# Recurrent attention with two feed-forward layers in float32: k and r of units 12 to 23 transposed by VectorE from blocks of 32x32 words instead of by TensorE

### What does this kernel compute?

```python
def _attn_ref(r, k, v, w, u):
    for t in range(S):
        kt, vt, rt = (k[:, :, t], v[:, :, t], r[:, :, t])
        cur = np.einsum('bhd,bhe->bhde', u[None] * kt, vt)
        y[:, :, t] = np.einsum('bhd,bhde->bhe', rt, state + cur)
        state = w[None, :, :, None] * state + np.einsum('bhd,bhe->bhde', kt, vt)

def _moe_ref(x, w_in, w_out):      # 3072 tokens, 384 -> 2048 -> 384
    r = np.maximum(x @ w_in, 0.0)
    return (r * r) @ w_out

def _moe2_ref(x, w_a, w_b, w_out): # 384 -> 1536 -> 384
    return ((x @ w_a) * (x @ w_b)) @ w_out
```

### What was edited?

For units 12 to 23 (`FLIPPED`), TensorE's turns are left out. k and r of these units are still loaded into `rkv` as before (GpSimd reads them there), and are loaded a second time, into the memory of `stage` (made larger, and now called `stage_words`), in blocks of 32 tokens by 32 words, so placed that transposing each 32x32 block on its own gives the layout of `kT` and `rT`. That takes 32 transfers for a pair (`load_blocks`), half of 32x8x32 words and half of 32x8x16. VectorE transposes all blocks of k with one instruction and those of r with another, and multiplies both in place with the tables (`flip`). A flip stands in the step of the old turn, ahead of `square`.

The block loads of pair e + 6 stand in SyncE's list behind `load_half(e + 4)`. Those of units 12 to 15 wait for the last weight split of layer 1 and for GpSimd's memsets of the unused words, the others until the flips of the units that had the place are done. Layer 2's first three weight tiles use the same memory, so their nine loads move from the start of block 1 to behind the last repack, and wait for all flips. The two waits of `turn_k` (y_made, state_made) stand ahead of the unit's `mix_state`.

```diff
+    FLIPPED = 12
+    B32 = 32
+    BLOCK_LOADS = 16 * 2 * 16
@@
-            beside[LATER if i in later else TURN][start + turns[i]] = e
+            beside[FLIP if e >= FLIPPED else LATER if i in later else TURN][start + turns[i]] = e
@@
-        stage = sb("stage", [P, STAGES, W2])
+        stage_words = sb("stage", [P, 2 * 4 * BT])
+        stage = stage_words[:, 0:STAGES * W2].rearrange("p (i w) -> p i w", i=STAGES)
@@
+        blocks_of_half = lambda e, x: stage_words[:, (2 * (e // 2 % 2) + x) * 2 * BT:(2 * (e // 2 % 2) + x + 1) * 2 * BT]
+        blocks_of = lambda e, x: blocks_of_half(e, x)[:, e % 2 * BT:(e % 2 + 1) * BT]
@@
+        def load_blocks(eng, e):
+            t0 = e // UNITS * P + e // 2 % 2 * T
+            for x, source in ((1, k), (0, r)):
+                to = blocks_of_half(e, x).rearrange("p (c i b d) -> p c i b d", i=2, b=2, d=B32)
+                for q in range(2):
+                    for part in range(2):
+                        rows, n = slice(q * HP + part * B32, q * HP + (part + 1) * B32), (B32, D - B32)[part]
+                        for i in range(2):
+                            for b in range(2):
+                                eng.dma_start(to[rows, :, i, b, 0:n],
+                                              source[2 * i:2 * i + 2, q ^ i::2, t0 + b * B32:t0 + (b + 1) * B32,
+                                                     part * B32:part * B32 + n].rearrange("p g t d -> t (p g) d"))\
+                                    .then_inc(blocks_loaded[e // 2 % 2], 16)
@@ SyncE
+            def blocks_free(e):
+                if e < FLIPPED + 4:
+                    after_split(sp, N1 - 1)
+                    sp.wait_ge(rest_zeroed, 1)
+                else:
+                    sp.wait_ge(k_flipped, e - 2 - FLIPPED)
+                    sp.wait_ge(r_flipped, e - 2 - FLIPPED)
@@
-                if n == 1:
-                    for i in range(N1, N1 + STAGES):
-                        load_weights(sp, i)
                 if n < LAST:
                     for e in range((n + 1) * UNITS, (n + 2) * UNITS, 2):
                         repack(sp, e)
                         if e + UNITS < ALL:
                             load_half(e + UNITS)
+                        if FLIPPED <= e + UNITS + 2 < ALL:
+                            blocks_free(e + UNITS + 2)
+                            load_blocks(sp, e + UNITS + 2)
+                if n == LAST - 1:
+                    sp.wait_ge(k_flipped, ALL - FLIPPED)
+                    sp.wait_ge(r_flipped, ALL - FLIPPED)
+                    for i in range(N1, N1 + STAGES):
+                        load_weights(sp, i)
@@ GpSimd, behind decay(3)
+            nc.gpsimd.memset(stage[:, 0, W1:W2 - P], 0.0)
+            nc.gpsimd.memset(stage[:, 1, W1:W2], 0.0)
+            nc.gpsimd.memset(stage_words[:, STAGES * W2:], 0.0).then_inc(rest_zeroed, 1)
@@ TensorE, mix_state
+                if e >= FLIPPED:
+                    pe.wait_ge(y_made, e)
+                    pe.wait_ge(state_made, kept(e))
@@ VectorE
+            def flip(e):
+                dve.wait_ge(blocks_loaded[e // 2 % 2], BLOCK_LOADS * ((e - FLIPPED) // UNITS + 1))
+                dve.wait_ge(scored, e)
+                dve.wait_ge(state_read, e - 3)
+                flat = lambda x: x.rearrange("p g t -> p (g t)")
+                nc.vector.transpose(flat(kT[:, :, :]), blocks_of(e, 1)).then_inc(k_flipped, 1)
+                nc.vector.transpose(flat(rT[:, e % 2, :, :]), blocks_of(e, 0)).then_inc(r_flipped, 1)
+                dve.wait_ge(k_flipped, e - FLIPPED + 1)
+                nc.vector.tensor_tensor(kT[0:PR], kT[0:PR], table_of(pow_down), ALU.mult).then_inc(k_scaled, 1)
+                dve.wait_ge(r_flipped, e - FLIPPED + 1)
+                nc.vector.tensor_tensor(rT[0:PR, e % 2, :, :], rT[0:PR, e % 2, :, :], table_of(pow_up), ALU.mult)\
+                    .then_inc(r_scaled, 1)
@@ VectorE, layer1
+                    s = n * N1 + f
+                    if s in beside[FLIP]:
+                        flip(beside[FLIP][s])
                     if ahead:
                         square(*ahead)
-                    s = n * N1 + f
+                    if s in beside[FLIP]:
+                        sum_diagonal(beside[FLIP][s])
```

More of the change, by code:

```diff
@@ L59, in attention_ffn_kernel @@
     assert LATE_SIZE >= LATE * TILE2 and (N2 - LATE) * TILE2 <= N1 * 2 * W1
-    TURN, LATER, SCORE, MIX, SPLIT = range(5)
-    beside = [{} for _ in range(5)]
+    TURN, LATER, FLIP, SCORE, MIX, SPLIT = range(6)
+    beside = [{} for _ in range(6)]
     def place(m, turns, later, mixes, splits):
@@ L195, in attention_ffn_kernel @@
         rows_set, masks_made, choice_made = sem("rows_set"), sem("masks_made"), sem("choice_made")
-        pads_zeroed = sem("pads_zeroed")
+        pads_zeroed, rest_zeroed = sem("pads_zeroed"), sem("rest_zeroed")
         table_step, tables_made = sem("table_step"), sem("tables_made")
@@ L203, in attention_ffn_kernel @@
         k_turned, r_turned = sem("k_turned"), sem("r_turned")
+        blocks_loaded = [sem(f"blocks_loaded{i}") for i in range(2)]
+        k_flipped, r_flipped = sem("k_flipped"), sem("r_flipped")
         k_scaled, r_scaled = sem("k_scaled"), sem("r_scaled")
```

### What did one profiled run look like?

How to read it: one execution, slowest core, us unless ns; L and a number is a source line. 1 busy time by engine, 2 the same in 40 slices (tenths; PEclk the granted TensorE clock), 3 DMA queues, 4 the chain that set the end, 5 groups by cost and what they waited for, 6 DMA issues and landing times.

```text
span 932.3 us, 16459 instructions
## 1 busy us (share of the span) xinstructions
PE 920.0 (99%) x7079; PEld 787.4 (84%) x7079; DVE 365.9 (39%) x566; ACT 286.3 (31%) x501; POOL 119.1 (13%) x124
## 2 busy tenths in 40 slices
PE   7999999999999999999999999999999999999997
PEld 6788888888888888888888888888888888888886
DVE  7677545444444444434653222322222222222222
ACT  3434332333232233334552212222222222222211
POOL 7255322223222221000000000000000000000000
PEclk9999999999999999999999999999999999999999
DMA  9946352403224031004330002002002002000001
GB/s 165 167 96 136 69 151 29 69 35 69 43 62 69 4 67 52 1 19 144 101 120 1 1 1 68 1 1 68 1 1 68 1 1 68 1 1 21 14 1 34
DMA packets 106167, 47.08 MB, mean 51 GB/s; under 512 B 78317, under 2 KB 104558, under 8 KB 106094
## 3 DMA queue, kind: packets, MB, share of 16 engines
q1 hardware_dynamic: 99200, 41.11, 19.6%
q10 hardware_dynamic: 6894, 4.92, 2.3%
HBM read 32.25 MB, written 9.44 MB: 45 GB/s over the span
## 4 chain that ended last, share of the span: by engine, by line
PE 96%; SPq 2%; DVE 0%; DMA 0%; issue 0%; ACT 0%; ACTq 0%
PE banks L769 11%; PE banks L771 11%; PE banks L770 11%; PE banks L655 8%; PE banks L656 7%; PE banks L659 7%; PE banks L639 7%; PE banks L641 7%; PE banks L640 7%; PE banks L783 5%; PE banks L787 5%; PE banks L784 5%; PE banks L518 2%; PE banks L564 1%; PE banks L577 1%; PE banks L548 1%
## 5 line engine op out<-in xcount | busy, mean ns | idle before, releaser
L1167 DVE TENSOR_TENSOR g_raw<-banks,g_raw 128x512 f32<-128x512 f32 x72 | 49.8, 692 | 277.1 <-PE banks L771 277.1
L769 PE MATMUL banks<-xT,weights 128*128 128x512 f32 x360 | 140.2, 389 | 0.0
L770 PE MATMUL banks<-xT,weights 128*128 128x512 f32 x360 | 140.0, 389 | 0.0
L771 PE MATMUL banks<-xT,weights 128*128 128x512 f32 x360 | 140.0, 389 | 0.0
L1076 DVE TENSOR_TENSOR g_lo<-banks,g_hi 128x512 fp32r<-128x512 f32 x96 | 66.4, 692 | 126.9 <-ACT g_hi L828 126.9
L655 PE MATMUL banks<-g_hi,weights 128*128 128x512 f32 x288 | 116.2, 403 | 0.0
L639 PE MATMUL banks<-xT,weights 128*128 128x512 f32 x288 | 112.6, 391 | 1.2 <-DVE g_lo L1076 0.9
L656 PE MATMUL banks<-g_hi,weights 128*128 128x512 f32 x288 | 112.3, 390 | 0.0
L641 PE MATMUL banks<-xT,weights 128*128 128x512 f32 x288 | 112.2, 389 | 0.0
L640 PE MATMUL banks<-xT,weights 128*128 128x512 f32 x288 | 112.1, 389 | 0.0
L828 ACT ACTIVATE g_hi<-banks 128x512 fp32r<-128x512 f32 x96 | 57.5, 599 | 153.4 <-PE banks L659 146.2
(11 more groups left out here) (118 smaller groups left out, 1240.0 us busy)
## 6 DMA issues: line engine op xcount, KB each, us to landing
rkv<-in_v SPq DMA_DIRECT2D x24, 192.0 KB, 4.4
x_dram<-x SPq DMA_DIRECT2D x6, 768.0 KB, 3.6
xT<-x_dram SPq DMA_DIRECT2D x6, 768.0 KB, 5.7
result<-x SPq DMA_DIRECT2D x20, 192.0 KB, 3.0
xT<-y_pad SPq DMA_DIRECT2D x22, 144.0 KB, 2.8
stage<-in_moe_w_out SPq DMA_DIRECT2D x16, 192.0 KB, 3.2
rkv<-in_k SPq DMA_DIRECT2D x12, 192.0 KB, 3.6
rkv<-in_k SPq DMA_DIRECT2D x24, 96.0 KB, 3.6
```

The costliest lines, as they stand in the source:

```text
L769: nc.tensor.matmul(dst, hi, xT[:, q, HI, kt, :], start=(kt == 0), stop=False)
L770: nc.tensor.matmul(dst, hi, xT[:, q, LO, kt, :], start=False, stop=False)
L771: last = nc.tensor.matmul(dst, lo, xT[:, q, HI, kt, :], start=False, stop=(kt == KT - 1))
```

### How fast was the old version?

| | |
|---|---|
| median of 3 runs | 934.81 us (934.31 to 935.14) |
| profiled execution, its own time | 934.05 us |
| its span, first to last instruction | 932.3 us |
| TensorE busy | 920.0 us, 99% of the span |
| VectorE busy | 365.9 us, 39% |
| ScalarE busy | 286.3 us, 31% |
| GpSimd busy | 119.1 us, 13% |
| DMA packets | 106167, 47.08 MB |

### What was predicted before the run?

TensorE, busy 920.0 of 932.3 us, was taken as the bound. Twelve turns removed gain 10.8 us, flips, block loads and moved loads cost nothing: profiled 934.05 to 923.25, plus 0.76 for the median, 924.0 us (922.8 to 928).

### Faster or slower?

Change in run time: -1.1%.

The changed kernel takes 924.04 us (median of 4 runs, 923.39 to 924.32), the kernel before 934.74 in the same comparison; the ratio is 0.9885 (95% interval 0.9867 to 0.9902). In a later comparison the changed kernel took 924.30 (ratio 0.9891, 0.9876 to 0.9906). The forecast was 924.0.

A forecast was written before the change was run, and what follows sets the result against it.

The forecast's parts named there:

- A turn costs 0.90 us, twelve 10.8: TensorE, layer 1: a step with a turn takes 4.98 us against 4.08 without; removing twelve gains 10.8 us.
- A transpose takes 0.60 us: VectorE's flip: one block transpose of 128x512 was taken as long as a multiplication, 0.60 us, bounded by 0.46 and 1.2.
- T: The time of one VectorE block transpose in a flip, two per flip; taken as 0.60 us.
- The cover holds while T is below 1.6 us: VectorE, unit 16's step: g_lo, delayed by the flip, still comes before TensorE's up-matmuls need it, 2.1 us early; cost zero.
- can only push the next square: VectorE, units 13, 17, 21: splitting two columns of x, some 1.0 us behind g_lo, delays only the next square.
- The slower rival: VectorE becomes the bound: four passes a transpose, 2.4 us, make g_lo late in twelve steps; 943 us, chance 0.04.
- still zero: The cost of the flips to the kernel's time if one VectorE transpose takes 1.2 us instead of 0.60.
- SyncE's issue takes 0.65 us: SyncE's queue: 32 block loads cost 20.8 us per pair, 6.1 us before the repack; late from 0.84 us an issue.
- 0.63 to 0.75 wherever one queue worked alone: SyncE's price in us per issue in the earlier trace, cited against the rival that its queue becomes the bound.
- Moved weight loads and memsets: Layer 2's nine weight loads behind the last repack keep 15 us of room; GpSimd's memsets, 1.3 us, fall into idle time; cost nothing.
- the two slower rivals: VectorE becomes the bound, 943 us, chance 0.04; SyncE's queue becomes the bound at 1.3 us an issue, 1000 us, chance 0.05.
- the rival at 934 us: TensorE finds another late signal (masks, diagonals) once the turns are gone, so the gain doesn't come; 934 us, chance 0.03.

### Why was the prediction right, point by point?

The mechanism was right: TensorE bounds the kernel, and the turns' own length went. That the forecast lies 0.04 us from the median is luck in part, since the runs themselves spread over 0.9 us.

- **A turn costs 0.90 us, twelve 10.8.** Right. The medians differ by 10.7 us, and putting the turns back took 10.7 to 11.0 again.
- **A transpose takes 0.60 us.** Right: 0.63 and 0.59 from start to start. The Trainium skill's page "VectorE: DVE Perf Modes", section "The three transpose paths", had led me to an estimate of 1.24 us by its 311 ns a tile; the trace has 0.60 for four tiles of four-byte words, half of it. It would have mattered: two transposes in place of one, T = 1.2, cost 2.8 us.
- **The cover holds while T is below 1.6 us.** Right for the plain step that I had worked it out on (first losses of 0.34 us at 3 x 0.60 = 1.8), wrong for six of twelve steps. The step of the argument that failed is the sentence that the steps of units 13, 17 and 21 "can only push the next square": behind g_lo stands the split of x, which the next block's first up-matmuls wait for. The steps behind a block's end were not looked at. In those kinds the room is 1.1 and 0.8 us, not 2.1, so T could be 1.0, not 1.6. The forecast stood since T was 0.60.
- **The slower rival decides from T = 2.05.** Too late: at 1.8 the kernel was already slower than the one before by 0.17% (ratio 1.0017, 1.0007 to 1.0026). At 2.4 it was 954, not 943, because of the two kinds and, past pauses of 2.3 us and more, at times the lower clock. The statement that T = 1.2 is "still zero" was wrong by 2.8 us.
- **SyncE's issue takes 0.65 us.** It took 0.52 to 0.59 on average over a pair's 32; the repacks came on time. The bound of "0.63 to 0.75 wherever one queue worked alone" was read too tightly: the two transfers at 247.39 of its own rows took 1.66 us, 0.83 each, just under the 0.84 at which it had a repack start late. The edge itself, between 25 to 26 us a pair (48 transfers, free) and 33 (64, 39 us lost), is where the prediction had it: 0.84 x 32 = 27 until a repack starts late. The packets, as reckoned, weren't the limit: from 32 to 64 transfers their number rose by only 2%. What the page "DMA: Bandwidth & Descriptors" of the Trainium skill says under "Bandwidth", that small transfers are ruled by their descriptors, is not what bound here; the count of transfers was, through the queue that issues them.
- **Moved weight loads and memsets.** No wait of TensorE for them is in the trace, and the run with the turns kept leaves no cost for them.
- **The chances.** They don't add up as given: the two slower rivals alone have 0.04 and 0.05, 0.09, where the forecast has 0.07 for slower, and the rival at 934 us has 0.03, where it has 0.02 for the same.

### What carries over to other kernels?

When an engine bounds a kernel, work moved off it pays by its length on that engine, read as the distance between steps with and without it, provided that every place where it lands has room. Work the room out for each kind of step, not for one: who stands behind the new work in its engine's queue, and who waits for that one (a split behind g_lo, a copy ahead of it, a mix one step on) differ by place; with the transposes made twice, one step to one side was worth 2.4 us and one to the other cost 4.2. Here a transfer of 8 to 32 KB cost the queue that issues it about half a microsecond, and halving it did not halve that, so count them against the time between two transfers that others wait for.

### What did the runs show of the hardware?

- VectorE's block transpose of 128x512 four-byte words took 670 to 702 ns (0.59 to 0.63 us from start to start), about as long as VectorE's other operations of 128x512 words (684 to 696 ns).
- The multiplication of 112x512 words in place with both sources in SBUF took 648 and 679 ns, the one out of PSUM 679 and 680.
- SyncE took 0.47 to 0.63 us to issue a block transfer, averaged over groups of 16 to 32 in a row. Cutting the transfers of 32x8x32 and 32x8x16 words in two did not make an issue shorter: 0.52 each in the rows shown with 32 and with 64 a pair.
- With the transposes made four times, TensorE's granted clock fell to its lower level after each of three pauses of 2.63 us (0.50 to 0.73 in stretches of 2 us, for about 4 us) and after two of three pauses of 2.33 us (0.61 and 0.53 from 271 to 275, 0.50 from 358 to 360). After the pause of 2.33 us that ended at 187.12 it stayed at 1.00, and the step took 8.82 us against 10.34 and 10.39.
- With the transposes made three times, no pause of 1.15 or 1.44 us was followed by a lower clock (three of each). With the six flips one step later as well, two pauses of 1.2 us in a row, with the 32 small matmuls of the mix between them, were followed by 0.50 in two cases of three.
- The first matmul after a pause, with the clock at 1.00, took 0.50 instead of 0.39 us.
